# Third bank of an attention kernel written beside the other two, with the matrix products of the values ahead of the transposes

### Which function is being tuned?

```python
B, H, S, D = 4, 8, 1152, 64              # float32
q_pool = q.reshape(B, H, S // 2, 2, D).mean(axis=3)
scores = matmul(q_pool, k.transpose(0, 1, 3, 2)) / sqrt(D)
attn = softmax(scores)
x = matmul(attn, v)                      # -> x: 2304 tokens x 512
h = x @ w_in                             # w_in: 512 x 2048
out = (h * tanh(softplus(h))) @ w_out    # w_out: 2048 x 512
```

### What was edited?

The upper and lower halves of the third bank are no longer written in two places. One function, `turn`, issues all transposes of a step: upper and lower rows in turn, with the lower list shifted so that the two halves of the third bank never run side by side; a semaphore orders them. TensorE's order in a step becomes scores, values, all transposes. ScalarE copies a finished unit's x ahead of the copy of `ring[0]` instead of behind it and the small exponential.

```diff
--- before.py
+++ after.py
@@ -531,57 +531,85 @@
                 if 0 <= step - 1 - LAG < N_TILES:
                     wait_kept(pe, step - 1 - LAG, 2)
 
-            def turn_halves(r):
-
-                pe.wait_ge(p_ready, r + 1)
-                for j in range(2):
-                    if r == 0:
-                        prep_read(pe, "queries", 2)
-                    else:
-                        wait_kept(pe, r - 1, j)
-                for t in range(TB):
-                    for j in range(2):
-                        rows = slice(j * HALF, (j + 1) * HALF)
-                        last = pe.transpose(ring[j][:, t * HALF:(t + 1) * HALF],
-                                            probs[r % N_P][rows, t * PART:(t + 1) * PART], ident[rows, rows])
-                        if t == TB - 1:
-                            last.then_inc(turned[j], 1)
-
-            def third_bank(step, half):
+            def turn(step):
+
 
 
                 kind, i = prep_of(step)
                 r = step - LAG
-                rows = slice(half * HALF, (half + 1) * HALF)
-                last = None
-                if not kind and not 0 <= r < N_TILES:
+                tile = 0 <= r < N_TILES
+                if not kind and not tile:
                     return
-                if half == 0:
-                    wait_third_bank(step)
+                p, j = divmod(i, 3)
+                operands = k_raw if kind == "keys" else q_sum
+                if kind and j == 0:
+                    if kind == "keys":
+                        pe.wait_ge(k_loaded, 128 * (p + 1))
+                    else:
+                        pe.wait_ge(q_summed, p + 1)
+                if tile:
+                    pe.wait_ge(p_ready, r + 1)
+                    for half in range(2):
+                        if r == 0:
+                            prep_read(pe, "queries", 2)
+                        else:
+                            wait_kept(pe, r - 1, half)
+                wait_third_bank(step)
+
+                def block(half, t):
+                    rows = slice(half * HALF, (half + 1) * HALF)
+                    return pe.transpose(ring[half][:, t * HALF:(t + 1) * HALF],
+                                        probs[r % N_P][rows, t * PART:(t + 1) * PART], ident[rows, rows])
+
+                def last_block(half):
+                    rows = slice(half * HALF, (half + 1) * HALF)
+                    return pe.transpose(ring[2][:, half * HALF:(half + 1) * HALF],
+                                        probs[r % N_P][rows, TB * PART:KB * PART], ident[rows, rows])
+
+                def operand(half, n):
+                    rows = slice(half * HALF, (half + 1) * HALF)
+                    c0 = (n + 1) * PART + half * HALF
+                    return pe.transpose(ring[2][:, c0:c0 + HALF], operands[rows, 3 * j + n].rearrange("p a d -> p (a d)"),
+                                        ident[rows, rows])
+
+                upper, lower = [0, 1, 2, 3, 4, 5, 6, 7], [0, 1, 2, 3, 4, 5, 6, 7]
+                if not tile:
+                    upper, lower = [9, 10, 11], [None, None, None, 9, 10, 11]
+                elif kind:
+                    upper, lower = [0, 8, 9, 10, 11, 1, 2, 3, 4, 5, 6, 7], lower + [9, 10, 11, 8]
                 else:
-                    pe.wait_ge(upper_done, 1 + sum(prep_of(n)[0] is not None or 0 <= n - LAG < N_TILES
-                                                   for n in range(step)))
-                if kind:
-                    p, j = divmod(i, 3)
-                    src = k_raw if kind == "keys" else q_sum
-                    if j == 0 and half == 0:
-                        if kind == "keys":
-                            pe.wait_ge(k_loaded, 128 * (p + 1))
+                    upper, lower = [0, 8, 1, 2, 3, 4, 5, 6, 7], lower + [8]
+                for n in range(len(lower)):
+                    if n < len(upper):
+                        t = upper[n]
+                        if t < TB:
+                            last = block(0, t)
+                        elif t == TB:
+                            last = last_block(0)
                         else:
-                            pe.wait_ge(q_summed, p + 1)
-                    for n in range(3):
-                        c0 = (n + 1) * PART + half * HALF
-                        last = pe.transpose(ring[2][:, c0:c0 + HALF], src[rows, 3 * j + n].rearrange("p a d -> p (a d)"),
-                                            ident[rows, rows])
-                    if half == 1:
+                            last = operand(0, t - KB)
+                        if t == TB - 1:
+                            last.then_inc(turned[0], 1)
+                        if t == (KB + 2 if kind else TB):
+                            last.then_inc(upper_done, 1)
+                    t = lower[n]
+                    if t is None:
+                        continue
+                    if t == (KB if kind else TB):
+                        pe.wait_ge(upper_done, 1 + sum(prep_of(m)[0] is not None or 0 <= m - LAG < N_TILES
+                                                       for m in range(step)))
+                    if t < TB:
+                        last = block(1, t)
+                    elif t == TB:
+                        last = last_block(1)
+                    else:
+                        last = operand(1, t - KB)
+                    if t == TB - 1:
+                        last.then_inc(turned[1], 1)
+                    if t == TB:
+                        last.then_inc(turned[2], 1)
+                    if t == KB + 2:
                         last.then_inc(kp_full if kind == "keys" else qp_full, 1)
-                if 0 <= r < N_TILES:
-                    last = pe.transpose(ring[2][:, half * HALF:(half + 1) * HALF],
-                                        probs[r % N_P][rows, TB * PART:KB * PART], ident[rows, rows])
-                    if half == 1:
-                        last.then_inc(turned[2], 1)
-                if half == 0:
-                    last.then_inc(upper_done, 1)
 
             def values(u, j):
 
@@ -654,15 +682,11 @@
                 turn_queries(i)
 
             for step in range(STEPS):
-                if step:
-                    third_bank(step - 1, 1)
                 if step < N_TILES:
                     scores(step)
-                if 0 <= step - LAG < N_TILES:
-                    turn_halves(step - LAG)
-                third_bank(step, 0)
                 for u, j in visits(step):
                     values(u, j)
+                turn(step)
                 if step in HIDDEN_AT:
                     hidden(HIDDEN_AT.index(step))
             pe.wait_ge(x_done, UNITS)
@@ -774,13 +798,13 @@
                 if step < N_TILES:
                     exps(step, 0)
                     exps(step, 1)
+                for u, j in visits(step):
+                    if j == len(VISITS[u % 2]) - 1:
+                        keep_x(u)
                 if 0 <= step - LAG < N_TILES:
                     keep_turned(step - LAG, 0)
                 if step < N_TILES:
                     shrinks(step)
-                for u, j in visits(step):
-                    if j == len(VISITS[u % 2]) - 1:
-                        keep_x(u)
                 if step == MISH_AT:
                     mish(0)
 
```

### What does the profiler show before the change?

The page is one execution under the profiler, slowest core; times in us unless marked ns, Lnnn a source line. Parts: engine busy times, 40 slices in busy tenths (PEclk is TensorE's granted clock), DMA queues, the critical chain, the costliest instruction groups (busy, mean ns, idle before and its releaser), DMA issues.

```text
span 882.4 us, 19307 instructions
## 1 busy us (share of the span) xinstructions
PE 860.6 (98%) x7406; PEld 650.4 (74%) x7406; DVE 452.1 (51%) x976; ACT 467.6 (53%) x1245; POOL 397.2 (45%) x484
## 2 busy tenths in 40 slices
PE   5999999999999999999999999999999999999998
PEld 3667766776676766666666688888888888888996
DVE  2777777787777777888784333311121112111210
ACT  3888888888888888888894421220012001200121
POOL 1889888898889888988885000000000000000000
PEclk9999999999999999999999999999999999999999
DMA  7812231323222231222010500010001000100011
GB/s 155 255 51 75 63 83 29 82 56 81 48 64 69 69 82 29 73 65 56 1 29 1 191 1 1 0 49 1 1 0 48 1 1 0 48 1 1 1 48 24
DMA packets 92315, 42.66 MB, mean 48 GB/s; under 512 B 77633, under 2 KB 83777, under 8 KB 92225
## 3 DMA queue, kind: packets, MB, share of 16 engines
q1 hardware_dynamic: 90576, 40.55, 17.1%
q10 hardware_dynamic: 1648, 0.89, 0.4%
HBM read 36.70 MB, written 4.72 MB: 47 GB/s over the span
## 4 chain that ended last, share of the span: by engine, by line
PE 85%; ACT 6%; POOL 3%; DVE 3%; issue 2%; DMA 0%; ACTq 0%; POOLq 0%
PE o_ps L598 15%; PE s_ps L518 13%; PE s_ps L622 8%; PE s_ps L623 7%; PE s_ps L624 7%; PE ring L545 6%; PE ring L644 5%; PE ring L643 5%; PE ring L645 5%; PE ring L574 3%; ACT probs L694 3%; POOL probs L464 3%; PE ring L579 2%; DVE neg_max L807 2%; PE o_ps L643 2%; PE o_ps L644 2%
## 5 line engine op out<-in xcount | busy, mean ns | idle before, releaser
L464 POOL TENSOR_TENSOR probs<-probs,factor 128x1152 f32<-128x1152 f32 x144 | 303.4, 2107 | 11.3
L807 DVE TENSOR_REDUCE neg_max<-s_ps 128x1 f32<-128x576 f32 x288 | 205.3, 752 | 95.5 <-PE s_ps L518 93.8
L694 ACT ACTIVATE probs<-s_ps,neg_max 128x576 f32<-128x576 f32 x288 | 211.3, 741 | 58.3 <-DVE neg_max L807 57.4
L518 PE MATMUL s_ps<-kT,qT 64*128 64x288 f32 (+1 forms) x1280 | 202.0, 432 | 4.0 <-ACT probs L694 3.4
L598 PE MATMUL o_ps<-pT,v 128*64 128x320 f32 (+1 forms) x1152 | 170.8, 418 | 0.4 <-ACT xT L716 0.4
L749 ACT ACTIVATE t_sb<-s_ps 128x1024 f32<-128x1024 f32 x36 | 36.9, 1026 | 252.9 <-PE s_ps L624 252.9
L858 DVE CAST g_hi<-t_sb 128x1024 fp32r<-128x1024 f32 x36 | 25.0, 694 | 264.0 <-PE ring L645 261.8
L710 ACT ACTIVATE pT<-ring 128x512 f32<-128x512 f32 (+1 forms) x288 | 127.3, 442 | 21.1 <-PE ring L579 20.3
L518 PEld LDWEIGHTS s_ps<-kT,qT 64*128 64x128 f32 (+1 forms) x1280 | 115.2, 180 | 26.9 <-ACT probs L694 14.2
L545 PEld LDWEIGHTS ring<-ident,probs 64*128 64x128 f32 x2304 | 108.5, 139 | 18.5 <-issue 14.8
L622 PE MATMUL s_ps<-x_hi,w_in_hi 128*128 128x512 f32 (+1 forms) x320 | 118.1, 369 | 0.6 <-ACT xT L719 0.6
(11 more groups left out here) (56 smaller groups left out, 942.3 us busy)
## 6 DMA issues: line engine op xcount, KB each, us to landing
v<-in_v_dram SPq DMA_DIRECT2D x32, 288.0 KB, 4.0
q_raw<-in_q_dram SPq DMA_DIRECT2D x15, 512.0 KB, 4.0
k_raw<-in_k_dram SPq DMA_DIRECT2D x62, 80.0 KB, 2.5
w_in_raw<-in_moe_w_in_dram SPq DMA_DIRECT2D x8, 512.0 KB, 8.4
w_out_raw<-in_moe_w_out_dram SPq DMA_DIRECT2D x8, 512.0 KB, 5.2
out_dram<-o_sb SPq DMA_DIRECT2D x16, 256.0 KB, 2.3
k_raw<-in_k_dram SPq DMA_DIRECT2D x62, 64.0 KB, 2.5
q_tail<-in_q_dram SPq DMA_DIRECT2D x30, 32.0 KB, 3.8
```

The lines of the kernel that those rows point to most:

```text
L464: pool.tensor_tensor(pieces, pieces, by, ALU.mult).then_inc(p_ready, 1)
L518: last = pe.matmul(dst, qT[p % 2][rows, q_cols(g, n)], kT[p % 2][rows, k_cols(g, half, j)], start=True, stop=True)
L694: act.activation(probs[r % N_P][:].rearrange("p (a c) -> p a c", a=2)[:, :, j * PW:(j + 1) * PW], scores_of(j), ACT.Exp, bias=neg_max[:, r ...
L807: dve.reduce_max(neg_max[:, r % N_S, j:j + 1], scores_of(j), axis=AX.XY, negate=True).then_inc(max_done, 1)
```

### How long did it take before?

| | before |
|---|---|
| time, median of 3 (lowest to highest) | 884.63 us (884.62 to 885.64) |
| profiled execution: its time, its span | 884.63 us, 882.4 us |
| granted TensorE clock, mean | 0.997 of full speed |
| busy: TensorE, VectorE, ScalarE, GpSimd | 98%, 51%, 53%, 45% of the span |
| from 100 to 400 us: TensorE busy | 148.81 and 148.52 of 150.00 us each |
| the same, ScalarE | 128.55 and 129.29 us |
| the same, GpSimd | 130.92 and 129.66 us |
| the same, VectorE | 114.49 and 118.11 us |
| copy of `ring[1]` by VectorE (L825) | 144 of them, 691 ns each |
| chain that ended last, by engine | PE 85%, ACT 6%, POOL 3%, DVE 3% |

### Faster or slower?

New time over old: 0.9941, so faster.

The kernel after takes 879.84 us (median of 4, 878.55 to 880.24) beside 884.62 us for the kernel before in the same runs (884.42 to 885.64). The ratio is 0.9941, 95% interval 0.9928 to 0.9955; the medians are 4.8 us apart, and the kernel after is 0.6% faster.

A forecast was written before the change was run, and what follows sets the result against it. The prediction took TensorE to bound the attention part, with its work hardly reduced and only waiting able to change. It summed 884.6 - 7.5 + 5.5 = 882.6 us, range 873 to 892.

The forecast's parts named there:

- The wait that was to go: Once per pair TensorE idles 0.24 us for the third bank, then upper transposes run alone 0.40 us; gone: -7.5 us.
- The reason given for its going: Third-bank copies get scores and values, about 2.2 us, between fillings, instead of scores and 16 transposes, about 1.6 us.
- Pairing is worth about nothing: Third bank's lower half already costs nothing beside the scores: 1.23 us with one lower transpose or four.
- New waits at a unit's first values: ScalarE's second exponential, x copy and bank copy outlast one scores block: 0.15 to 0.2 us in 31 units, +5.5 us.
- The way to the other side: VectorE's copy and sums delay maxima about 0.4 us; 0.3 us in two steps per pair, 891.6 us; slower 0.34.

### Why was the prediction partly right?

**The main cause.** The kernel got faster because a steady pair of heads (nine steps, numbered 0 to 8) takes 27.82 instead of 28.55 us in the attention part. In step 5 TensorE no longer waits for ScalarE's copy out of the third bank (the one with the ninth column block and the next pair's keys or queries), with four transposes then running alone: 3.95 instead of 4.38 us. In steps 6 to 8 it takes 0.41 us less; step 1 gives 0.21 us back. Three edits are needed together: one place for all transposes, the values between scores and transposes, and the x copy first on ScalarE. The kernel before took 884.6 to 885.0 us. With the one place alone the time was 904.4 us; with the values in between and the x copy first, but the third bank in two blocks, 922.1 us; with all but the x copy's new place, 885.7 us; with all three, 879.8 us.

**The wait that was to go (forecast -7.5 us): right in kind, too large.** The prediction took 0.5 us in each of 15 pairs for TensorE's wait on the key copy and the lone transposes behind it. The change takes 0.43 us off step 5. The old kernel with the last key group, and the query group behind it, moved one step later, so that the short step 4 turns none, loses that wait without the change: its step 5 falls by 0.38 us, 0.11 us come back in the two steps after, and the time is 881.8 against 885.0 us, 3.2 us less.

**The reason given for its going: wrong.** The prediction said that the copies get about 2.2 us between one filling and the next. With all transposes in one place but the values put last, and the x copy left behind the bank copy, that distance is as long, and yet TensorE waited 20.2 us for key and query copies, and the kernel took 904.4 us. Many of these waits have no x copy ahead of them in ScalarE's step, as the one below. What counts is when ScalarE reaches the copies. They stand behind the two exponentials, which wait for the step's own scores; the values must stand between the scores and the transposes so that ScalarE is through when the next filling begins. With the values last, TensorE stood idle for 0.33 us and began the transposes at 257.26 us, 0.25 us after the copy ended at 257.01.

**"Pairing is worth about nothing": the step that failed.** The prediction held that writing the two row halves of the third bank side by side saves nothing. It was read from stretches that end with the scores, where four lower transposes cost no more than one (1.23 us both). The cost lies elsewhere: the lower half enters the next block of transposes late. In the old order, where one step turns keys or queries and its neighbour doesn't, the two halves are unequal between two values blocks. From the start of the scores to the first values the kernel before takes 1.72 us where each half has one third-bank transpose (step 0), 1.90 to 1.92 us where one half has four (steps 1, 6 and 7), and 1.96 us where both have (steps 2 and 4; means over pairs 3 to 10). So an unequal stretch costs nearly as much as a long one. Ahead of the ninth step's scores, whose weights have 64 columns and not 128, four lower transposes aren't free even at once: 0.75 us from the last values to these scores, 0.56 us with one. The old order has eight such costly stretches in a pair, the new one six; at about 0.19 us each that is an estimate of 0.38 us, beside the 0.41 us by which steps 6 to 8 are shorter. Moving one query group a step earlier takes 0.12 us off a steady pair in the old order (28.55 to 28.43) and nothing in the new (27.82 to 27.84). So the effect is there; that it makes up all of the 0.41 us is worked out, not shown by a run, and in the total that move made no measured difference (ratio 0.9997, 0.9988 to 1.0006). The Trainium skill, page "TensorE: Matmul & The Clock Gate", section "Why this matters for your kernels", says that small matmuls in distinct row groups run concurrently; the trace agrees: in the kernel after 18 transposes in two halves take 0.62 us (261.96 to 262.58), 0.03 us each, while four upper ones without a partner took 0.27 us, 0.07 us each, in the kernel that wrote the third bank in two blocks behind the values.

**New waits at a unit's first values (forecast +5.5 us): not there.** The prediction feared that ScalarE's exponential, the x copy and the bank copy wouldn't be done in one scores block. From 100 to 400 us TensorE waited for no copy at all; in the place read, x and the bank are out 0.06 us before they are needed. It is the x copy's place that does this: put back behind the bank copy, TensorE waits 11.5 us for it, step 0 takes 3.14 instead of 2.77 us, step 5 4.22 instead of 3.95, and the kernel 5.9 us more (885.7 us). The forecast of +5.5 us is near what that order costs, but it was made for the order in the diff, and there the step was wrong.

**The way to the other side: real, but smaller.** The prediction's rival was VectorE's copy ahead of the maxima, at 0.3 us in two steps of each pair, 9 us. In a steady pair it shows in one step: step 1 takes 3.16 instead of 2.95 us, about 3 us over 15 pairs. In one such place (pair 9) the maxima of step 0 start right behind VectorE's copy and sums, 1.01 us after its scores (263.59 against 262.58), and the next scores, which need the exponentials, take 1.42 us instead of 1.19. The same chain rules the last pair, which turns no keys or queries: 24.98 instead of 23.43 us. No run took this chain away alone.

**The sum.** 882.6 us was forecast, 879.8 measured. The gain per pair, 0.73 us, would make 11 us in 15 pairs. The leads at fixed places say where the rest went: 7.6 us at the first scores of pair 12, 6.7 us at those of pair 15 (435.47 against 442.17), 5.1 us at the last tile's (460.45 against 465.60), 4.5 us in the span. The prediction had no term for pairs 12 to 15, where the change loses 2.5 us. The forecast came close by luck: a gain left out (unequal halves) and a loss that didn't come outweighed a gain taken too large and losses taken too small.

### What carries over to other kernels?

When a bank is shared, don't count the time between its fillings; find what its reader must finish first in program order, and put independent work of the writer into just that time. A reordering can be several edits that lose or gain nothing until all are there (here +19 us with the merge alone, +37 us with the two others alone, and +1 us with the x copy's move missing), so an edit that fails by itself isn't refuted, and its partner should be sought in the wait that it creates. Compare the starts of the same step across kernels: a mean over a period hides a gain in one step and a loss in the next.

### What was not expected of the hardware?

Two halves of TensorE's rows stay skewed across blocks: with four lower transposes queued beside the scores, the scores' first upper matmul starts 0.01 us behind the first of them (251.17 and 251.18 us in the kernel before), and the debt appears only in the block after the scores: its transposes take 0.68 us (259.55 to 260.23) instead of the 0.51 us (240.71 to 241.22) that they take where one lower transpose was queued. Breaking that stagger is expensive: the lower transposes behind the upper ones, with the scores behind both, made every steady step at least 0.12 us longer than in the kernel after, and most of those that turned keys or queries by 0.42 to 0.55 us.

The Trainium skill, page "PSUM — Partial Sum Buffer", section "PSUM bank collisions raise a hardware error", quotes that "different row tiles are not able to access the same PSUM bank at the same time". No run here let both halves write the third bank at once, so none shows it; after the change the upper half's block in the third bank (262.08 to 262.30 us) and the lower's (262.52 to 262.74) don't overlap in the one place read.
